# Transform and first routing in one block: routing tiles in the dead filter spectra, rows loaded ahead of and between the last stores

## The edit

It does six things.

- The transform and the first routing stand in one block. Each engine's list of `first_routing` follows its list of `attention` with no barrier between.
- `SPEC` stays allocated to the end of the kernel. `Space` cuts tiles out of it, one behind another: those of `Constants`, the 13 tables (class `Tables`) and nearly all tiles of the first routing. The matching tiles (`at_hi`, `at_lo`, `lo_first`, `lo_row`) are cut out of `POOLED`, and the PSUM tiles of the routing are banks of the transform's `ps`. `run` lies in `bias1`.
- What first writes to `SPEC` waits for `prod_done` at 128: ACT ahead of the tables, SP ahead of the identity matrix, DVE and POOL ahead of their memsets. DVE waits for all stores ahead of the matching.
- The issue of the tables on ACT is split: four of them behind unit 61's and 62's last copies, nine at the end of the transform's list.
- SP's list: the store of 12 zero rows moves to the start of the kernel. Behind the last store of chunk 6 SP loads load units 0 to 3, and puts 4 to 10 between the seven stores of the last chunk, one behind each. Load units 0 to 10 read rows of the first sequence alone. Load unit 11 waits for all stores.
- From load unit 6 on a load waits, as before, until the buffer's last reader is done (`xt_done`).

The diff, without lines that only change their indentation, and cut to its core:

```
-def attention(nc, io, att):
+def attention(nc, io, att, ctx, block, spec, tables, k):
...
-        SPEC = sb("SPEC", [128, NU, 2, F4])
+    SPEC = spec[:].rearrange("p (u x f) -> p u x f", u=NU, x=2)
...
+        sp.wait_ge(cleared, 7)
+        sp.dma_start(att[1 + ROWS:1 + NB * 128, 0:D], zero[:]).then_inc(tail_out, 16)
...
-            sp.wait_ge(cleared, 7)
-            sp.dma_start(att[1 + ROWS:1 + NB * 128, 0:D], zero[:]).then_inc(tail_out, 16)
-            for part in range((NT - NX + 1) % CU, NP_OUT):
-                store(NC - 2, part)
-            for part in range(NP_OUT):
-                store(NC - 1, part)
-            for k in range(2):
-                sp.wait_ge(x_out[k], 16 * NP_OUT * (NC // 2))
-            sp.wait_ge(tail_out, 16)
+        assert (NT - NX + 1) % CU == NP_OUT
+        fft.store_part = lambda part: store(NC - 1, part)
...
+            if t == NT - 1:
+                act.wait_ge(prod_done, 2 * NT)
+                tables.load(act, io, k, 0, 4)
+        tables.load(act, io, k, 4, N_TABLES)
...
-        at_hi = [sb(f"at_hi{n}", [128, MG // LANES, TA * TMAX, LANES], BF16) for n in range(RING)]
+    at_hi = [late.take([128, MG // LANES, TA * TMAX, LANES], BF16) for n in range(RING)]
...
+    psx = [ps[0][:, 0, :], ps[0][:, 1, :], ps[1][:, 0, :]]
+    psl = [ps[1][:, 1, :], ps[2][:, 0, :], ps[2][:, 1, :]]
+    prank, ptotal = ps[3][:, 0, :], ps[3][:, 1, :]
...
+        sp.wait_ge(fft.prod_done, 2 * fft.NT)
+        sp.dma_start(k.identity[:], io["identity"]).then_inc(tables_in, 16)
+        for n in range(2):
+            sp.wait_ge(fft.x_out[n], 16 * fft.NP_OUT * (fft.NC // (2 * B)))
+        load(0)
+        sp.wait_ge(cleared, 1)
+        sp.dma_start(wg[:, 0:NE], io["w_gate"]).then_inc(tables_in, 16)
+        for u in range(1, FORE):
+            load(u)
+        for part in range(fft.NP_OUT):
+            fft.store_part(part)
+            if FORE + part < EARLY:
+                load(FORE + part)
+        sp.wait_ge(fft.tail_out, 16)
+        for n in range(2):
+            sp.wait_ge(fft.x_out[n], 16 * fft.NP_OUT * (fft.NC // 2))
+        for u in range(EARLY, NU):
+            load(u)
...
+        dve.wait_ge(fft.prod_done, 2 * fft.NT)
...
+        for n in range(2):
+            dve.wait_ge(fft.x_out[n], 16 * fft.NP_OUT * (fft.NC // 2))
...
+        pool.wait_ge(fft.prod_done, 2 * fft.NT)
```

More of the change, by code:

```diff
@@ L35 @@
 G = 4
+F4 = 2 * G * H1
 NU = D // G
@@ L616 @@
+    return fft
 class Chain:
@@ L890, in write_plan, with first_routing @@
     dve.sem_inc(done, 1)
-def first_routing(nc, io, k, att):
+def first_routing(nc, io, k, att, ctx, block, space, tables, fft):
     UG = 8
@@ new lines, in first_routing, with sb, sem @@
+    late = Space(fft.POOLED)
+    def sb(name, shape, dt=F32):
+        return space.take(shape, dt)
+    def sem(name):
+        return ctx.enter_context(nc.semaphore(f"r1_{name}"))
+    x = [sb(f"x{n}", [128, UG, D]) for n in range(XB)]
+    xT = [sb(f"xT{n}", [128, 512]) for n in range(PB)]
+    wg = sb("wg", [D, NWG])
+    valid, penalty, mod_i, brow, ids = tables.valid, tables.penalty, tables.mod_i, tables.brow, tables.ids
+    not_after_f, count_f, row, first_f = tables.not_after, tables.count, tables.row, tables.first
@@ new lines, in first_routing @@
+    const_in = tables.loaded
+    mod = sb("mod", [128, NB])
+    nmod = sb("nmod", [128, NB])
+    bias = sb("bias", [128, NB, NE])
+    meta = sb("meta", [128, NB, PITCH - D])
+    pad = sb("pad", [1, PITCH])
+    not_after = sb("not_after", [128, 128], BF16)
+    lg = sb("lg", [128, GB, NE])
+    mx = sb("mx", [128, GB])
+    z = [sb(f"z{n}", [128, GB, NE]) for n in range(2)]
+    key = sb("key", [128, GB, NE])
+    km = sb("km", [128, GB])
+    ez = [sb(f"ez{n}", [128, GB, NE]) for n in range(2)]
@@ new lines, in first_routing @@
+    hi_f = sb("hi_f", [128, NB])
+    hi = sb("hi", [128, NB], BF16)
+    lo = sb("lo", [128, NB], BF16)
+    count = sb("count", [128, TA * TMAX, LANES], BF16)
+    first = sb("first", [128, NB], BF16)
+    at_hi = [late.take([128, MG // LANES, TA * TMAX, LANES], BF16) for n in range(RING)]
+    at_lo = [late.take([128, MG // LANES, 128, LANES], BF16) for n in range(RING)]
+    lo_first = [late.take([128, MG // LANES, 128, LANES], BF16) for n in range(RING)]
+    lo_row = [late.take([128, MG // LANES, 128, LANES], BF16) for n in range(RING)]
@@ L1214, in _ @@
-            for j in range(len(GROUPS)):
-                choose(j)
-                gates(j)
-                places(j)
-            j = len(GROUPS) - 1
-            held = run[j][:, :, GROUPS[j][1] - 1]
-            ch.step(nc.vector.tensor_scalar(room[:], held, 1.0 / T, (T - 1) / (2.0 * T), ALU.mult, ALU.add))
-            ch.step(nc.vector.tensor_tensor(out=k.cursor[:], in0=held, in1=k.origin[:], op=ALU.add))
-            ch.settle()
-            ch.step(nc.vector.tensor_scalar(room[:], room[:], ROUND, None, ALU.add))
@@ new lines, in _ @@
+        for j in range(len(GROUPS)):
+            choose(j)
+            gates(j)
+            places(j)
+        j = len(GROUPS) - 1
+        held = run[j][:, :, GROUPS[j][1] - 1]
+        ch.step(nc.vector.tensor_scalar(room[:], held, 1.0 / T, (T - 1) / (2.0 * T), ALU.mult, ALU.add))
+        ch.step(nc.vector.tensor_tensor(out=k.cursor[:], in0=held, in1=k.origin[:], op=ALU.add))
+        ch.settle()
+        ch.step(nc.vector.tensor_scalar(room[:], room[:], ROUND, None, ALU.add))
+        ch.settle()
@@ new lines, in _ @@
+        ch.step(nc.vector.tensor_scalar(room[:], room[:], -ROUND, float(T), ALU.add, ALU.mult))
+        ch.settle()
+        ch.step(nc.vector.tensor_tensor_scan(upto[:], ones[:], room[:], 0.0, ALU.mult, ALU.add))
+        ch.settle()
+        ch.step(nc.vector.tensor_tensor(out=upto[:], in0=upto[:], in1=room[:], op=ALU.subtract))
+        ch.settle()
+        for e in range(1, NE):
+            ch.step(nc.vector.scalar_tensor_tensor(out=pos[:], in0=oh[:, e, :], scalar=upto[:, e:e + 1], in1=pos[:],
@@ L1275, in _ @@
[L1275 to L1284 removed]
+        ch.step(nc.vector.tensor_scalar(hi_f[:], pos[:], 1.0 / 128, -63.5 / 128, ALU.mult, ALU.add))
```

1449 lines of the change are left out of this document (715 added, 734 removed).

## The program it belongs to

```
batch, seq, d_model = (2, 11456, 128)          # N = 22912 rows, E = 8 experts, F = 1024
u = x * v
y = irfft(rfft(u, n=2*S, axis=1) * rfft(h_filt, n=2*S, axis=0), n=2*S, axis=1)[:, :S, :]
attn = x * y
# first mixture of experts, the routing of which is what matters here
logits = attn @ w_gate + modality_bias[modality_id]
e_idx = argmax(logits);  gate_w = softmax(logits)[e_idx]
out[mask] = gate_w[mask, None] * (relu(x[mask] @ w1[e]) @ w2[e])      # for each expert e
```

## The kernel as it stood

| what | value |
|---|---|
| median of 3 runs | 2070.45 us (2068.55 to 2072.69) |
| the profiled execution | 2073.08 us, its span 2071.3 us |
| mean granted TensorE clock | 0.97 of full speed |
| busy share of the span: PE, DVE, ACT, POOL | 92%, 71%, 57%, 44% |
| block 1, block 2, block 3 begin at | 0, 593.6 and 737.3 us |

### Profiler output for the unedited kernel

One profiled execution on the slowest core, in us unless ns is written; L12 is line 12 of the kernel. 1 busy time (PEld: TensorE's weight loads), 2 busy tenths in 40 slices (PEclk: granted clock), 3 DMA queues, 4 the chain that ended last, 5 costly groups with the idle time before them and its releaser, 6 DMA issues.

```text
span 2071.3 us, 37065 instructions
## 1 busy us (share of the span) xinstructions
PE 1897.4 (92%) x10045; PEld 1448.4 (70%) x10046; DVE 1474.9 (71%) x3252; ACT 1170.7 (57%) x2455; POOL 905.6 (44%) x877
## 2 busy tenths in 40 slices
PE   8999999999848669999999999998799999999996
PEld 5777777767548556667666766666588888878785
DVE  4759999999925956565656665665677777777775
ACT  1885555555414445565656565656466666666664
POOL 1455555555210046565666666665433333333333
PEclk9999999999969889999999999999899999999998
DMA  2003555555478011111111111122611121121211
GB/s 85 1 24 89 120 125 123 122 124 124 81 172 165 5 61 41 38 40 41 39 42 39 42 39 42 37 42 49 123 45 42 46 63 42 46 80 45 76 59 52
DMA packets 233367, 138.07 MB, mean 67 GB/s; under 512 B 142168, under 2 KB 221090, under 8 KB 233170
## 3 DMA queue, kind: packets, MB, share of 16 engines
q1 hardware_dynamic: 209474, 96.51, 20.3%
q0 software_dynamic: 21952, 39.76, 7.0%
q10 hardware_dynamic: 1872, 0.93, 0.1%
HBM read 96.17 MB, written 43.09 MB: 67 GB/s over the span
## 4 chain that ended last, share of the span: by engine, by line
PE 34%; issue 14%; POOL 8%; DVE 3%; ACT 3%; SPq 1%; DMA 1%; another core or an unknown queue 0%; POOLq 0%; ACTq 0%; DVEq 0%
PE moe_ph L1336 6%; PE moe_ph L1332 6%; PE moe_ph L1333 5%; PE moe_po L1336 5%; PE moe_po L1332 4%; PE moe_po L1333 4%; POOL moe_x L1772 4%; POOL rows L1765 3%; POOL moe_norm L1786 1%; ACT moe_sq L1569 1%; PE moe_pback L1961 1%; ACT moe_o L1573 1%; DVE moe_h_lo L1664 1%; PE moe_px L1939 1%; PE moe_pback L1491 1%
## 5 line engine op out<-in xcount | busy, mean ns | idle before, releaser
L1664 DVE SCALAR_TENSOR_TENSOR moe_h_lo<-moe_ph,moe_h_hi 128x512 fp32r<-128x512 f32 x376 | 256.9, 688 | 155.8 <-ACT moe_h_hi L1561 75.0
L2157 POOL DMA_INDIRECT out<-moe_o,moe_idx x196 | 192.1, 980 | 393.8 <-DVE moe_o L2089 345.6
L2079 DVE SCALAR_TENSOR_TENSOR moe_h_lo<-moe_ph,moe_h_hi 128x512 fp32r<-128x512 f32 x384 | 260.0, 689 | 133.0 <-ACT moe_h_hi L2017 105.5
L1332 PE MATMUL moe_ph<-moe_x_hi,moe_w_hi 128*128 128x512 f32 x760 | 313.9, 413 | 25.5 <-issue 21.3
L1336 PE MATMUL moe_po<-moe_h_lo,moe_w_hi 128*128 128x512 f32 x760 | 312.9, 412 | 20.0 <-DVE moe_h_lo L1664 12.0
L1332 PE MATMUL moe_po<-moe_h_hi,moe_w_hi 128*128 128x512 f32 x760 | 310.0, 408 | 6.3 <-ACT moe_h_hi L1561 3.8
L1561 ACT ACTIVATE moe_h_hi<-moe_ph 128x512 fp32r<-128x512 f32 x376 | 215.1, 619 | 158.2 <-PE moe_ph L1336 93.0
L2017 ACT ACTIVATE moe_h_hi<-moe_ph 128x512 fp32r<-128x512 f32 x384 | 229.8, 598 | 126.5 <-PE moe_ph L1336 103.2
L1336 PE MATMUL moe_ph<-moe_x_lo,moe_w_hi 128*128 128x512 f32 x760 | 299.3, 394 | 0.0
L1333 PE MATMUL moe_ph<-moe_x_hi,moe_w_lo 128*128 128x512 f32 x760 | 299.3, 394 | 0.0
L1333 PE MATMUL moe_po<-moe_h_hi,moe_w_lo 128*128 128x512 f32 x760 | 297.8, 392 | 0.0
(11 more groups left out here) (240 smaller groups left out, 3282.0 us busy)
## 6 DMA issues: line engine op xcount, KB each, us to landing
moe_x<-rows SPq DMA_DIRECT2D x49, 260.0 KB
X<-in_x SPq DMA_DIRECT2D x64, 192.5 KB, 5.4
V<-in_v SPq DMA_DIRECT2D x64, 192.5 KB, 4.3
XF<-in_xf SPq DMA_DIRECT2D x64, 192.5 KB, 2.5
moe_w_raw<-in_moe_w SPq DMA_DIRECT2D x24, 512.0 KB, 4.0
r_x<-attention SPq DMA_DIRECT2D x23, 512.0 KB, 4.4
attention<-POOLED SPq DMA_DIRECT2D x48, 220.0 KB
rows<-moe_out,moe_r_idx POOLq DMA_INDIRECT x196
```

Of the source, the lines that this page charges most:

```text
L1332: nc.tensor.matmul(o, hi, m_hi, start=start, stop=False)
L1664: nc.vector.scalar_tensor_tensor(out=h_lo[c][:], in0=ph[c % 4][:], scalar=0.0, in1=h_hi[c][:].bitcast(F32), op0=ALU.max, op1=ALU.subtract) ...
L2079: nc.vector.scalar_tensor_tensor(out=h_lo[c][:], in0=ph[c % 4][:], scalar=0.0, in1=h_hi[c][:].bitcast(F32), op0=ALU.max, op1=ALU.subtract) ...
L2157: pool.indirect_dma_start(dst, bass.IndirectOffsetOnAxis(ap=idx[:, a:a + 1].bitcast(U32), axis=0), o[:, a, :], None, bounds_check=last_row ...
```

## Measured

Faster: a run takes 0.8% less time than it did.

The changed kernel takes 2051.83 us in the median of 5 runs (2047.70 to 2061.29), the kernel before 2070.45 (2068.17 to 2072.69). The ratio is 0.992, with a 95% interval of 0.9892 to 0.9948. The medians differ by 18.6 us, where 21.0 was forecast. The profiled execution took 2061.29 us with a span of 2059.1. It is the longest of the five: single stretches are read from it, not the whole time.

The account below looks back on a forecast made before the run. ACT's late start, not the rows, was taken to bound the routing. With rows and clock counted, turn(11) comes at 610.9 instead of 631.92: 2070.45 - 21.0 = 2049.5 us, range 2042 to 2057.

Parts of the forecast that it names:

- ACT's start: Start of the routing: ACT's first copy of turned rows at 574.8 instead of 602.22, 27.4 us earlier.
- matching losing its pace: Rival, DVE's matching on tiles cut from float32: steps of 4.26 instead of 2.38 us, 43 us more, 2092.8; chance 0.03.
- no gain at all: Rival, the last stores: early loads hold them up by another 17 us, 4.5 a load, so the change gives nothing; chance 0.03.
- loads 0 to 3, put at nothing: SP's queue ahead of the last seven stores: in by 572 at 1.6 us of transfer each, adding nothing to the stores.
- a load queues behind a store, added in full: Last seven stores: six loads at 1.63 us add 9.8, last store lands at 603.0, 604.0 with the tables.
- What PE would see of it: PE in the first routing: idle about 1.7 us ahead of unit 9, and again for unit 10.
- Rows 10 and 11: End of the early loads: turn(10) at 605.6 instead of 601.9, turn(11) at 608.4 instead of 604.5.
- Half clock: PE after its pauses: one load unit at half clock costs 2.5 us; bounds none to 5.2.
- The sum: turn(11) in effect at 610.9 instead of 631.92, 21.0 us earlier; median 2049.5, later pace unchanged.
- the forecast's own range: Whole kernel: 2045 to 2054 us, a gain of 16.5 to 25.5, from the bounds of stores and clock; chance 0.57.
- no rows are late: Rival, row loads fill the stores' idle share, last store near 598.0, ACT alone sets the start: 27.4 us, 2043.1; chance 0.2.
- The share of 0.63: DMA share in the stores' stretch before the change, taken as speaking for loads hiding beside the stores.

Follow-up runs that it names:

- e6: The changed kernel, unchanged, profiled and compared once more; ratio 0.9927 to the kernel before.
- e1: The changed kernel with all row loads behind all stores, tables and lists as in the change; ratio 0.9999 to the kernel before.
- e2: The changed kernel with loads 0 to 3 ahead of the last seven stores, none between, the others behind all stores; ratio 0.9961 to the kernel before.
- e3: e2 with loads 4 to 10 issued by ACT, two ahead of its first copy, five behind copies of units 0 to 4; ratio 0.9872 to the kernel before.
- e5: The kernel before, unchanged, profiled and compared once more; ratio 1.0005 to the kernel before.
- e11: e3 repeated unchanged, in the same comparison as e9 and e10; ratio 0.9869 to the kernel before (2040.33 against 2067.21 us).
- e10: e2 with stores 1, 3 and 5 of the last chunk issued by ACT ahead of its first copy, SP the others; ratio 0.9941 to the kernel before.
- e7: e2 with loads 4 to 10 issued by POOL, from 6 on behind the buffer's last reader; ratio 0.9927 to the kernel before.
- e8: e3 with six loads ahead of the stores instead of four, loads 6 to 10 by ACT behind its copies; ratio 0.9934 to the kernel before.
- e9: The changed kernel with four loads ahead of the stores and ACT issuing load u+4 behind its copies of unit u; ratio 0.989 to the kernel before.
- e12: e2 with stores 1, 3, 5 by ACT behind units 0, 2, 4, and loads 4 to 10 on SP's queue among and behind its stores; ratio 0.9911 to the kernel before.

## Afterwards

### Why the prediction was nearly right

**What bounds the kernel, and the direction: right.** ACT's start moved by the forecast amount: predicted 574.8, measured 574.86. That agreement has two errors in it: block 1 ended 1.8 later, and the nine tables, at 0.5 each instead of 0.66 and begun beside the last copy, were issued 4.1 behind it instead of 5.9. Measured from the last `finish` it stood at 1.0, where 2.8 was forecast. One of the four early tables was held for 2.35 us and hidden, with 0.5 to spare (issues end at 564.03, the copy starts at 564.49). DVE had its tables at 580.43, predicted at most 581.0, and matching kept its pace (104.8 us from turn(11) to the last cast, as before). Two rivals fell with that: matching losing its pace, and no gain at all.

**The term that was mis-sized: loads 0 to 3, put at nothing.** The prediction had them "in by 572", ahead of the stores, and added 1.0 for the tables. Measured from the last `finish`, the last store landed at 35.2 (34.9 in e6), where 32.0 was forecast. Of the difference 2.1 lie in what goes ahead, and e1 and e2 part it: with the tables alone the stores landed at 21.3 and with the four loads at 24.3. So the loads cost 3.0 instead of nothing, and the tables nothing that can be seen instead of 1.0; two errors with opposite signs. In the trace SP began load 0 at 566.19 and was held 2.33 us in its issue, and it issued loads 1 to 3 only from 569.48, for 3.47 us. They were still under way when the first store was issued, and the first pair of store and load took 6.0 instead of 4.3. The other 1.1 lie in the six loads between: 1.8 each instead of 1.63. The step "a load queues behind a store, added in full" is shown by e2 and by e3. What PE would see of it was put too low: 1.7 us of idle time ahead of unit 9 and again ahead of unit 10. PE waited six times, from unit 5 on, for 10.1 us in all. The earlier ones cost nothing more, because the last of them, for load 10, sets the end.

**Rows 10 and 11.** Load 10 was there 3.2 us after the last store (2.8 in e6), not 1.6: turn(10) stands at 38.4 instead of 33.6. Half clock was put at 2.5 and cost 1.7: logits(10) took 3.29 instead of 1.93 and turn(10) 1.40 instead of 1.04, at a granted clock of 0.60 (window 612 to 616). In e6 it did not come. turn(11) was so at 42.7 and 40.4, and the forecast, with its 2.5, at 38.9. The prediction let load 11 set turn(11). In both traces it was load 10: turn(11) followed turn(10) at PE's own pace, and PE did not wait for load 11.

**The sum.** From the last `finish` to the last cast the changed kernel gained 17.3 and, in the second pair (e5, e6), 20.9; forecast 21.0. Two small things come off that the sum did not have. The last `finish` came later, by 1.8 and 0.6 us, in all but one of the twelve merged kernels' traces later than in both of the kernel before; and the execution is 2.1 to 2.2 longer than its span, where the kernel before has 1.8. By the traces that leaves some 15 and 20 us. The comparisons gave 18.6 and 15.5, and the 3 to 5 us between trace and comparison, with opposite signs, are not explained; single executions differ by as much. The forecast of 0.990 for the ratio lies in the first interval and just below the second one, so it was too good by some 2 to 6 us, and the 15.5 lies just outside the forecast's own range (16.5 to 25.5). What makes block 1 a little longer was not tried apart: in the first trace PE's transforms at 57 us ran slow (clock 0.65 in the window 55 to 62, 0.97 before), which would explain most of it there; in e6 the same window reads 0.98, and it explains nothing.

**The rival "no rows are late"** was wrong for the change, and its price of 27.4 was right for what ends in that state: e3 and e11, where the loads use the stores' idle share from another queue, give 25 to 27. In these two runs PE waited for rows at most 0.6 us. The share of 0.63, which spoke for it, is idle time that another queue can fill and the same queue can not. The Trainium skill (DMA: Bandwidth & Descriptors, Queues, rings and completion order) has the reason that I weighed, ring order within a queue; the runs agree with it (1.8 us a load in SP's queue, 0.3 to 0.5 in ACT's). Its section "Issuing engines are not separate DMA queues" says that issuing from several engines only saves issue time. Here the measurement differs: the same seven stores, in two queues, landed at 18.7 instead of 24.3. Issue time as a store has it with none ahead in its queue (0.62 to 0.70 us in e10, some 2 us for three) does not account for those 5.6 us. What in a queue of stores holds it at a share of 0.64 stays open.

### What to carry to other kernels

When transfers with small pieces leave the DMA engines partly idle, put the large loads that must come meanwhile on another engine's queue, not between them. Time them for their reader. If some of them come ahead of the small ones or against other loads, the small ones finish late and run alone at the end (e7 and e8: landed at 32.4 and 33.6, against 26.1 to 28.2 in e3, e9 and e11). Behind a small one in its queue each pays its full time (the change, e12). How many to issue ahead is not settled: e3 and e9 differ in that, and their intervals overlap. And when two blocks are merged, ask first which load would come earlier for it: the merge alone gave nothing (e1).

### What the runs showed of the hardware that I had not expected

- Stores of 128-byte pieces in one queue run at a DMA share of 0.64 and 80 GB/s (e2). In two queues they run at 0.66 to 0.85 and 93 to 109 GB/s (e10, 580 to 590 us).
- An issue can hold its engine for long when the queue has work ahead: a load behind a store takes 3.7 us of SP's time, and three stores in a row 9.3 of ACT's.
- The second early table (128 by 8 floats) took 2.35 us of ACT's time, where its neighbours took 0.45, and 2.1 to 2.7 in all other merged kernels. Only one table stood ahead of it in its queue, and in the kernel before the same table took 0.45. The cause is open.
